# The magnitudes M ride in the unused columns of the K and Q transposes

**Profile.** How to read it: one execution, slowest core, us unless ns; L and a number is a source line. 1 busy time by engine, 2 the same in 40 slices (tenths; PEclk the granted TensorE clock), 3 DMA queues, 4 the chain that set the end, 5 groups by cost and what they waited for, 6 DMA issues and landing times.

```text
span 1401.3 us, 30908 instructions
## 1 busy us (share of the span) xinstructions
PE 1272.9 (91%) x12320; PEld 812.2 (58%) x12320; DVE 783.2 (56%) x1189; ACT 490.1 (35%) x1040; POOL 529.9 (38%) x720
## 2 busy tenths in 40 slices
PE   0476689999999999999999999999999999999998
PEld 0375546656565556656565556656565566665555
DVE  7877666664757646664757646564757555341101
ACT  2433334434342434434342434334343342321100
POOL 3505072643545443643545353643555452000000
PEclk9987789999999999999999999999999999999999
DMA  3940101101010201101010201110010100000000
GB/s 85 224 143 24 40 14 37 17 29 33 2 44 2 53 20 36 17 24 38 2 43 2 53 19 38 16 35 27 2 43 2 49 13 1 10 1 18 1 0 18
DMA packets 55552, 44.63 MB, mean 32 GB/s; under 512 B 39904, under 2 KB 45280, under 8 KB 55392
## 3 DMA queue, kind: packets, MB, share of 16 engines
q1 hardware_dynamic: 51936, 37.76, 10.7%
q10 hardware_dynamic: 3456, 4.72, 0.9%
HBM read 37.75 MB, written 7.08 MB: 32 GB/s over the span
## 4 chain that ended last, share of the span: by engine, by line
PE 76%; DVE 9%; POOL 6%; issue 4%; ACT 3%; DMA 2%; SPq 0%; DVEq 0%; ACTq 0%; POOLq 0%
PE mo L459 27%; PE mo L466 14%; PE mo L473 14%; PE mo L480 7%; PE tr L521 3%; PE sc L554 3%; POOL chain_tmp L332 2%; PE mo L488 2%; DMA un<-in_a_im_dram 2%; PE sc L583 2%; PE sc L560 1%; POOL q L369 1%; PE sc L547 1%; POOL un L333 1%; PE tr L603 1%
## 5 line engine op out<-in xcount | busy, mean ns | idle before, releaser
L473 PE MATMUL mo<-x2T,w_sb 128*128 128x384 f32 x864 | 298.4, 494 | 4.7 <-ACT x2T L658 4.7
L473 PEld LDWEIGHTS mo<-x2T,w_sb 128*128 128x128 f32 x864 | 157.9, 190 | 107.3 <-ACT x2T L658 7.1
L459 PE MATMUL mo<-xT,wg_sb 128*128 128x384 f32 x576 | 207.7, 498 | 0.0
L459 PE MATMUL mo<-xT,wv_sb 128*128 128x384 f32 x576 | 205.8, 494 | 0.0
L466 PE MATMUL mo<-h,wo_sb 128*128 128x384 f32 x576 | 198.5, 490 | 0.0
L890 DVE TENSOR_TENSOR QT<-QT,MB 96x768 f32<-96x768 f32 x96 | 100.5, 1046 | 85.9 <-PE sc L554 52.6
L459 PEld LDWEIGHTS mo<-xT,wg_sb 128*128 128x128 f32 x576 | 107.2, 193 | 66.1 <-issue 2.4
L466 PEld LDWEIGHTS mo<-h,wo_sb 128*128 128x128 f32 x576 | 105.0, 190 | 63.5 <-issue 1.4
L459 PEld LDWEIGHTS mo<-xT,wv_sb 128*128 128x128 f32 x576 | 104.4, 190 | 61.2
L762 ACT COPY MK<-KT 96x768 f32<-96x768 f32 x80 | 74.0, 925 | 182.7 <-DVE KT L880 182.5
L880 DVE TENSOR_TENSOR KT<-KT,MB 96x768 f32<-96x768 f32 x96 | 118.4, 1234 | 1.6 <-DVE h L861 1.5
(11 more groups left out here) (133 smaller groups left out, 1753.5 us busy)
## 6 DMA issues: line engine op xcount, KB each, us to landing
kn<-in_k_dram SPq DMA_DIRECT2D x16, 288.0 KB, 4.4
qn<-in_q_dram SPq DMA_DIRECT2D x16, 288.0 KB, 4.4
out_dram<-x2T ACTq DMA_DIRECT2D x24, 192.0 KB, 1.9
un<-in_a_re_dram SPq DMA_DIRECT2D x15, 288.0 KB, 3.1
un<-in_a_im_dram SPq DMA_DIRECT2D x15, 288.0 KB, 3.3
w_sb<-in_moe_w_dram SPq DMA_DIRECT2D x3, 1152.0 KB, 16.0
v_turned<-in_v_dram SPq DMA_DIRECT2D x8, 288.0 KB
wo_sb<-in_moe_w_out_dram SPq DMA_DIRECT2D x1, 2304.0 KB, 22.8
```

The lines of the kernel that those rows point to most:

```text
L459: last = nc.tensor.matmul(mo[bank][:, 0:TOK], w[:, c, g * P:(g + 1) * P], xT[:, c, :], start=c == 0, stop=c == KM - 1)
L473: last = nc.tensor.matmul(mo[bank][:, 0:TOK], w3_sb[i][:, c, g * P:(g + 1) * P], x2T[:, c, :], start=c == 0, stop=c == KM - 1)
```

**Old kernel.**

| what | before |
|---|---|
| time, median of 3 | 1402.88 us (1402.06 to 1403.19) |
| time of the profiled execution | 1403.09 us |
| span of the profile | 1401.3 us |
| TensorE matmuls busy (PE) | 1272.9 us, 91% |
| TensorE weight loads busy (PEld) | 812.2 us, 58% |
| VectorE busy (DVE) | 783.2 us, 56% |
| GpSimd busy (POOL) | 529.9 us, 38% |
| ScalarE busy (ACT) | 490.1 us, 35% |
| TensorE's share of the chain that ended last | 76% |
| mean granted clock, share of full speed | 0.978 |

**Task.**

```python
mag = np.sqrt(a_re * a_re + a_im * a_im)
scale = np.minimum(mag, 0.999) / (mag + 1e-06)
a_re_n, a_im_n = (a_re * scale, a_im * scale)
for t in range(S):
    ar, ai = (a_re_n[:, :, t, :, None], a_im_n[:, :, t, :, None])
    new_re = ar * S_re - ai * S_im
    new_im = ar * S_im + ai * S_re
    kv = np.einsum('bhd,bhe->bhde', k[:, :, t], v[:, :, t])
    S_re, S_im = (new_re + kv, new_im)
    y[:, :, t] = np.einsum('bhd,bhde->bhe', q[:, :, t], S_re)
x = y.transpose(0, 2, 1, 3).reshape(B * S, H * D)
g = x @ w_gate
x = (g * (1.0 / (1.0 + np.exp(-g))) * (x @ w_val)) @ w_out
h = np.maximum(np.maximum(x @ w1, x @ w2), x @ w3)
out = h @ w_out2
```

**Change tried.** K and Q have 96 columns per token each, and a transpose takes 128. K's buffer and Q's buffer become 128 columns wide: the 32 extra columns of K's hold M of dimensions 0 to 31, those of Q's hold M of dimensions 32 to 47 twice, interleaved. The columns of K and Q themselves are reordered to match (32 real, 32 imaginary, then 16 real and imaginary interleaved). The three M groups of transposes are gone: six groups (T0 to T5) are left, each writing 128 rows of PSUM. ScalarE copies rows 96 to 127 of the three K groups to rows 0 to 31 of MT, VectorE those of the three Q groups to rows 64 to 95, and one VectorE copy (W) puts rows 0 to 31 of MT into rows 32 to 63. Building M takes three smaller VectorE instructions in place of two. The positions of several steps move, and the numbering of the PSUM banks follows. The diff, cut to its core:

```diff
-TR_BP, TR_PRE = 9, 10
-TR_K, TR_Y = 11, 14
-TR_SLOT = 8
+TURNS = 2 * J // 4
+TR_BP, TR_PRE = TURNS, TURNS + 1
+TR_K, TR_Y = TURNS + 2, TURNS + 5
+TR_SLOT = TURNS + 7
 VPAD = 16
 VW = D + 2 * VPAD
 CG = 32
+LO, REST = slice(0, CG), slice(CG, D)
+ROWS_M = slice(E2, P)
...
-    att = [(0.2 + 0.45 * i, ("T", i)) for i in range(9)]
-    att += [(1.6, "M"), (3.0, "B"), *score_steps(4.9, 1.9)]
+    att = [(at, ("T", i)) for i, at in enumerate((0.2, 0.6, 1.3, 2.0, 2.5, 3.0))]
+    att += [(2.25, "M"), (2.3, "W"), (3.8, "B"), *score_steps(4.9, 1.9, 2.6)]
     att += [(20.8, ("K", 0)), (21.1, ("K", 1)), (21.5, ("K", 2)), (22.9, "U"), (24.8, ("Y", 0)), (25.4, ("Y", 1))]
-    att += [(3.2, "d6"), (4.0, "bp"), (13.2, "pre"), (13.6, "c0"), (15.2, "c1"), (16.8, "c2"),
+    att += [(4.0, "d6"), (3.9, "bp"), (13.0, "pre"), (13.4, "c0"), (15.0, "c1"), (16.6, "c2"),
...
-    att = [(0.5 + 0.9 * i, ("T", i)) for i in range(9)]
-    att += [(3.6, "M"), (6.1, "B"), *((9.5 + 3.4 * (at - 9.5), a) for at, a in score_steps(9.5, 1.0))]
+    att = [(0.5 + 1.2 * i, ("T", i)) for i in range(TURNS)]
+    att += [(4.0, "M"), (4.1, "W"), (6.9, "B"), *((9.5 + 3.4 * (at - 9.5), a) for at, a in score_steps(9.5, 1.0, 1.5))]
...
-        q2, m2 = sb("q2", [P, J, 2, D]), sb("m2", [P, J, 2, D])
-        k2 = sb("k2", [P, J, 2, D])
+        q2, k2 = sb("q2", [P, J, P]), sb("k2", [P, J, P])
...
+        def turned(bank, face, lo=0, n=E2):
+
+            return free(bank[:], face * HG, [[1, HG], [HQ, NB], [P, 4]], lo, n)
+
+        def tokens_by_face(dst, face, j0, lo=0, n=E2):
+
+            if face:
+                return free(dst[:], FW + UT - 1 - j0, [[UT, HG], [-J, NB], [-1, 4]], lo, n)
+            return free(dst[:], j0, [[UT, HG], [J, NB], [1, 4]], lo, n)
...
         def turn(eng, dst, src, un, done):
 
-            for c in range(2):
-                ins = eng.tensor_tensor(dst[:, :, c, :], src[:], un[:, c], ALU.mult)
+            plane = J * D
+            for at, n, cols in ((0, CG, [[CG, 2], [1, CG]]), (CG, D - CG, [[1, 2], [2, D - CG]])):
+                ins = eng.tensor_tensor(free(dst[:], 2 * at, [[P, J], *cols]), free(src[:], at, [[D, J], [0, 2], [1, n]]),
+                                        free(un, at, [[D, J], [plane, 2], [1, n]]), ALU.mult)
             ins.then_inc(done, 1)
...
                 elif a[0] == "T":
                     i = a[1]
                     if i == 0:
                         pe.wait_ge(k_rot, per_slot(b, p, 1, 1))
-                    if i == 3:
                         pe.wait_ge(m_ready, per_slot(b, p, 1, 1))
-                    if i == 6:
+                    if i == TURNS // 2:
                         pe.wait_ge(q_rot, per_slot(b, p, 1, 1))
-                    wait(pe, tr_drained[i % 2], tr_value(b, p, i) - 1)
+                    wait(pe, tr_drained[tr_at(p, i)], tr_value(b, p, i) - 1)
+                    if i == TURNS - 1:
+                        pe.wait_ge(m_copied, per_slot(b, p, 3, 1))
                     for jj in range(4):
-                        j = (i % 3) * 4 + jj
-                        src = (k2, m2, q2)[i // 3]
-                        src = src[:, j].rearrange("x c d -> x (c d)")
-                        last = nc.tensor.transpose(tr[i % 2][0:E2, jj * P:(jj + 1) * P], src, ident[:])
-                    last.then_inc(tr_filled[i % 2], 1)
+                        last = nc.tensor.transpose(tr[tr_at(p, i)][:, jj * P:(jj + 1) * P],
+                                                   (k2, q2)[i // 3][:, i % 3 * 4 + jj], ident[:])
+                    last.then_inc(tr_filled[tr_at(p, i)], 1)
...
-                    dst = (KT, MT, QT)[i // 3]
+                    act.wait_ge(tr_filled[tr_at(p, i)], tr_value(b, p, i))
                     for face in range(FACES):
-                        src = free(tr[i % 2][0:E2, :], face * HG, [[1, HG], [HQ, NB], [P, 4]])
-                        j0 = i % 3 * 4
-                        if face:
-                            to = free(dst[:], FW + UT - 1 - j0, [[UT, HG], [-J, NB], [-1, 4]])
-                        else:
-                            to = free(dst[:], j0, [[UT, HG], [J, NB], [1, 4]])
-                        ins = nc.scalar.copy(to, src)
-                    ins.then_inc(tr_drained[i % 2], 1)
+                        ins = nc.scalar.copy(tokens_by_face((KT, QT)[i // 3], face, i % 3 * 4),
+                                             turned(tr[tr_at(p, i)], face))
+                        if i < 3:
+                            ins = nc.scalar.copy(tokens_by_face(MT, face, i * 4, 0, CG),
+                                                 turned(tr[tr_at(p, i)], face, E2, CG))
+                    ins.then_inc(tr_drained[tr_at(p, i)], 1)
...
-                        dve.wait_ge(tr_filled[5 % 2], tr_value(b, p, 5))
+                        dve.wait_ge(tr_filled[tr_at(p, TURNS - 1)], tr_value(b, p, TURNS - 1))
+                    nc.vector.scalar_tensor_tensor(out=k2[:, :, ROWS_M], in0=tmp[:, 0, :, LO], scalar=MAGMAX,
+                                                   in1=tmp[:, 1, :, LO], op0=ALU.min, op1=ALU.mult)
                     for c in range(2):
-                        ins = nc.vector.scalar_tensor_tensor(out=m2[:, :, c, :], in0=tmp[:, 0], scalar=MAGMAX,
-                                                             in1=tmp[:, 1], op0=ALU.min, op1=ALU.mult)
+                        ins = nc.vector.scalar_tensor_tensor(out=q2[:, :, E2 + c:P:2], in0=tmp[:, 0, :, REST],
+                                                             scalar=MAGMAX, in1=tmp[:, 1, :, REST], op0=ALU.min,
+                                                             op1=ALU.mult)
                     ins.then_inc(m_ready, 1)
...
+                elif a[0] == "T" and a[1] >= 3:
+                    i = a[1]
+                    dve.wait_ge(tr_filled[tr_at(p, i)], tr_value(b, p, i))
+                    for face in range(FACES):
+                        ins = nc.vector.tensor_copy(tokens_by_face(MT, face, i % 3 * 4, 2 * CG, CG),
+                                                    turned(tr[tr_at(p, i)], face, E2, CG))
+                    ins.then_inc(m_copied, 1)
+                elif a == "W":
+                    for f in (1, 2):
+                        dve.wait_ge(tr_drained[tr_at(p, f)], tr_value(b, p, f))
+                    nc.vector.tensor_copy(MT[CG:2 * CG, :], MT[0:CG, :]).then_inc(m_doubled, 1)
...
-                    for g in (4, 5):
-                        dve.wait_ge(tr_drained[g % 2], tr_value(b, p, g))
+                    dve.wait_ge(m_doubled, per_slot(b, p, 1, 1))
+                    dve.wait_ge(m_copied, per_slot(b, p, 3, 3))
```

More of the change, by code:

```diff
@@ L93, in parts, with score_steps @@
     return K1 // KM if F_O1 <= f < F_W else K2 // KM if f >= F_O2 else 1
-def score_steps(start, every):
+def score_steps(start, every, head):
     at = [start + every * i for i in range(STEPS)] + [start + every * (STEPS - 1) + 1.0]
     steps = [(at[i], ("S", i)) for i in range(STEPS)]
-    steps += [(at[0] - 1.5, ("L", 0))]
+    steps += [(at[0] - head, ("L", 0))]
     steps += [(at[i - 1] + (0.35 if i > 6 else -0.4), ("L", i)) for i in range(2, STEPS + 1)]
@@ L218, in program @@
         mk_built = sem("mk_built")
+        m_copied, m_doubled = sem("m_copied"), sem("m_doubled")
         mo_filled = [sem(f"mo_filled{i}") for i in range(4)]
@@ L239, in has @@
         def has(b, p, a):
-            norm = isinstance(a, str) and a not in ("M", "B", "X", "U")
+            norm = isinstance(a, str) and a not in ("M", "W", "B", "X", "U")
             return not (isinstance(b, int) and norm and p + (a in AHEAD) + 1 >= SLOTS)
@@ L265, in ended, with tr_at @@
             return isinstance(b, int) and b == B - 1 and (p, i) > (SLOTS - 1, TR_PRE)
+        def tr_at(p, i):
+            return (p * TR_SLOT + i) % 2 if p >= 0 else i - TR_BP
         def tr_value(b, p, i):
@@ L270, in tr_value @@
                 return 1
-            return b * (SLOTS * TR_SLOT) + (p * TR_SLOT + i // 2 + 2 - ended(b, p, i))
+            return b * (SLOTS * TR_SLOT // 2) + ((p * TR_SLOT + i + 2 - 2 * ended(b, p, i)) // 2 + 1)
         def sc_value(b, p, i):
@@ L290, in last_y @@
             for f in (TR_Y, TR_Y + 1):
-                eng.wait_ge(tr_filled[f % 2], tr_value(b, p - 1, f))
+                eng.wait_ge(tr_filled[tr_at(p - 1, f)], tr_value(b, p - 1, f))
         def free(ap, at, dims, lo=0, n=None):
@@ L408, in load_v @@
                     for f in (TR_Y, TR_Y + 1):
-                        sp.wait_ge(tr_filled[f % 2], tr_value(b, p - 1, f))
+                        sp.wait_ge(tr_filled[tr_at(p - 1, f)], tr_value(b, p - 1, f))
                         sp.sem_inc(sp_gate, 1)
@@ L454, in moe_fill @@
                     for i in (TR_Y, TR_Y + 1):
-                        pe.wait_ge(tr_drained[i % 2], tr_value(b, t * QUADS + QUADS - 1, i))
+                        pe.wait_ge(tr_drained[tr_at(t * QUADS + QUADS - 1, i)], tr_value(b, t * QUADS + QUADS - 1, i))
                 if f < F_O1:
```

(76 more changed lines are left out.)

3 lines of the change are left out of this document (1 added, 2 removed).

**Forecast.** From 270 us TensorE was taken to set the time. Saving 1.0 to 1.3 us a slot, 14 to 18 us in all, with waits about equal and VectorE off the path, gave 1387 us, range 1379 to 1398.

**Outcome.** The edit cost 1.2% of the run time.

The kernel with the change takes 1419.91 us (median of 4 runs, 1418.84 to 1420.79) against 1402.47 us for the kernel before (4 runs, 1402.06 to 1403.19): a ratio of 1.0123, 95% interval 1.0106 to 1.0141. It is slower by 17 us. The profiled execution took 1420.6 us, its span is 1418.8 us, the mean granted clock 0.973.

What follows compares the result with a forecast made beforehand.

Steps and rivals of the forecast that it cites:

- TensorE bounds the steady slots, and 12 transposes fewer save 1.0 to 1.3 us a slot: Fourteen of 16 attention slots, from 270 us: 36 transposes cost 3.9 us, the remaining 24 cost 2.6 to 2.9.
- The waits between transposes should stay about equal: TensorE waiting for ScalarE's copies: 0.65 us a slot before; after, 1.1 with a table load ahead, 0.3 otherwise.
- VectorE ... off TensorE's path if the block products and the first Q update still end before the second score step, where I see about 1 us to spare: VectorE's some 4 us of added work in a 77 us slot would not delay TensorE, with about 1 us spare.
- The added work itself: VectorE, each slot: six copies of about 0.37 us and a doubling, some 4 us, less a little in building M.
- the doubling: VectorE's copy of 1,536 elements per row: at most two products of 0.96 us.
- The strongest way to the other side: Block products after the last transpose delay TensorE 2 us a slot: 28 lost against 16 saved, about 1415; slower 0.07.
- The two early slots: The first two attention slots are latency chains in which TensorE waits anyway; nothing was expected from them.

**Why the prediction was wrong.**

**The main cause: the saving came, and two waits of about equal size took it back.** From 250 to 1250 us, thirteen slots, TensorE's transposes of K, M and Q were busy 64.9 us before and 46.9 after, 18 us less. Against that, TensorE waited 9.9 us at score step S1, where it had not waited at all, 10.5 us more between the transposes (18.1 for 7.6), and 4.2 us for GpSimd before two small transposes; four more stretches at half clock cost 6.8 us. Together these terms explain some 13 of the 17.5 us; the rest was not traced. Both waits were shown by taking them away: with the one at S1 gone the kernel took 1405.3 us, with most of the other gone 1416.9, and with both moves 1397.1, at the upper end of the predicted range.

**The wait at S1: M became complete too late for VectorE.** In the kernel before, M's transposes came before Q's, and VectorE had the block products and the next M ready before score step S0. With M riding in K's and Q's groups, M is complete only when the last transpose is copied, and everything VectorE does with it has to fit between that and S1. In the slot at 661 us that queue took 10.8 us from the last transpose (671.95) to the end of the Q update: copies 1.0, block products 3.5, the next slot's M 2.6, a gate product 0.6, the Q update 2.8, and small gaps. TensorE was ready for S1 after 9.1 us and waited 1.7. It did so, by 1.5 to 1.7 us, in the six slots that begin with a gate activation, 9.9 us in all. Moving the building of the next slot's M out of this queue, and nothing else, brought the kernel from 1419.9 to 1405.3 us; the rest of these 14.6 us is the clock, which had no half-speed stretch in that profile. Moving M's groups to the end in the kernel before, without any new copy, made that one slower, 1464.2 us against 1402.3, with 38.8 us of waits at S1 and some 29 us lost at half clock.

**TensorE bounds the steady slots, and 12 transposes fewer save 1.0 to 1.3 us a slot: right.** In the last slot, which has no gate activation at its start and no step bp, S0 came 12.9 us after the first transpose where it had come after 14.2, and the transposes' busy time fell by 1.4 us a slot. The term was there; it was spent. (The prediction counted fourteen slots; thirteen begin at 257 us or later.)

**"The waits between transposes should stay about equal": one of the two steps that failed.** They rose from 7.6 to 18.1 us. The prediction took 0.65 us a slot for the kernel before, where thirteen waits came to 3.7 us, 0.29 each. For the change it gave 1.1 us to a slot that begins with a gate activation; the fourth and fifth groups waited 0.92 and 0.81 us there, because ScalarE's table load and activation (1.28 and 0.49 us) stand ahead of eight copies of 0.37 us, and in two such slots the third group waited 2.7 to 2.8 us, where 1.8 and 2.1 had been waited before. Its 0.3 us for the other slots was right. Moving that activation behind the copies took the transposes' waits back to 7.6 us, but alone it brought only 1416.9 us: S1's waits stayed and came to 13.3 us, and the half-clock stretches of that profile cost some 5 us more. Both moves together gave 1397.1 us, 0.5% under the kernel before.

**"VectorE ... off TensorE's path if the block products and the first Q update still end before the second score step, where I see about 1 us to spare": the other step that failed.** There was not 1 us to spare but 1.7 us too little. The added work itself was sized about right (the doubling at half its bound). What was missing is that instructions which had been there already moved behind the last transpose, beside GpSimd's work on the next phases (bp), and cost more there: the Q update's median went from 1.99 to 2.71 us, and two short instructions that need 0.70 us alone took 2.13. With VectorE's new copies left out, S1 did not wait either (1405.3 us), and only 0.8 of the 2.7 us by which the queue became shorter were the copies themselves.

**The strongest way to the other side was named, and given too little weight.** The prediction had the late Q update cost 2 us in each of 14 slots, ending at 1415 us. It cost 1.5 to 1.7 in six, so that 1415 lies near the measured 1419.9 is luck. Two terms were not in the sum at all: four more stretches of 3.4 us at half clock (6.8 us), and up to 0.9 us in slots without a gate activation where two small transposes for the next slot's phases, now due earlier, waited for GpSimd (4.2 us). Those slots won 2.9 us in all where 1.0 to 1.3 us each was expected. The two early slots, expected to be neutral, were: the first feed-forward matmuls began at 174.4 us before and 174.7 after.

The clock's part differs between executions of the same kernel (mean 0.971 to 0.976 in the ten with the next M built late), so of the single microseconds beyond the waits not all is settled. That the longer waits brought the additional half-clock stretches was not shown: with VectorE's copies left out S1 did not wait, and four such stretches were there. Why the clock falls in one slot and not in the next like it stays open.

**What to carry to other kernels.**

When work is folded into other work, ask when its result is complete, not only what it costs: the last piece now sets the start of everything that reads it. Add up the whole queue of the in-order engine between that moment and the step that waits for it, the instructions that were already there included, and take their durations at the place they move to. After a wait has been removed upstream, read the other waits and the clock before judging by the time: here one move took away 10 us of waits whether alone or with the other, and brought 3 us alone and 8 on top of the other.

**What the runs showed of the hardware that was not expected.**

VectorE and GpSimd stood in each other's way one instruction at a time: a Q update that takes 1.755 us at its shortest took 2.83 beside a GpSimd product of 1.23 us that started with it, and the GpSimd instruction that came next, one of 0.45 us elsewhere in that slot, took 1.84 and ended 0.3 us after the Q update. The Trainium skill, "SBUF — State Buffer", section "SBUF: two separate sides", says that the two engines share a port pair by an exclusive lock held for a whole instruction, also when VectorE reads two SBUF inputs; this case's trace agrees with these numbers.

A copy of 32 rows by 1,536 elements within SBUF took 0.95 us on VectorE, while a copy of 32 rows by 256 out of PSUM took 0.42. TensorE's granted clock fell to half behind waits of which the longest was 2.8 us, once behind one of 1.7, with the engine busy again by then, and one such stretch (3.4 us at 0.50) costs as much as the wait for the Q update in a slot.
